# Reordered loads and gate work at the start of an attention stage, and output gates by exp(-o) with one joint reciprocal

## What was changed

The loads are issued in another order (groups 0 and 1, then the rest of the gates, group 2, the output gates of chunk 0, group 3). The scans of phases 1 and 2 are cut into steps that stand behind later weighings; the fp32r splits of these phases, and the copies of sums and state in the first four groups, run on ScalarE. The output gate is exp(-o), computed on ScalarE a group at a time; VectorE takes one reciprocal of (1 + exp(-o)) * max(|den|, 1), and GpSimd multiplies with the numerator. The filler matmuls go from 6 to 9 at the start and from two to one in each of the first four groups.

```diff
     def attention_sp(sp):
-        sp.wait_ge(sem("pads_zero"), 1)
-        load_group(0)
+        for i in range(2):
+            sp.wait_ge(sem("pads_zero"), i + 1)
+            load_group(i)
         load_gate(sp, 0, T, S)
+        sp.wait_ge(sem("pads_zero"), SLOTS)
+        load_group(2)
         load_o(0)
-        sp.wait_ge(sem("pads_zero"), SLOTS)
-        for i in range(1, SLOTS):
-            load_group(i)
+        load_group(3)
...
         def open_out(i):
-            pool.wait_ge(sem("num_scaled"), i + 1)
-            pool.wait_ge(sem("sig_ready"), phase + 1)
-            pool.tensor_tensor(y, scaled_num[i % 2][:, :, :], y, ALU.mult).then_inc(sem("y_ready"), 1)
+            pool.wait_ge(sem("scale_ready"), i + 1)
+            pool.tensor_tensor(y, numden[i % 2][:, :, 0:D], scale[i % 2][:, :, :], ALU.mult).then_inc(sem("y_ready"), 1)
...
     def attention_act(act):
-        def open_gates(phase):
-            act.wait_ge(sem(f"o_in{phase}"), 16)
-            act.activation(o, o, ACT.Sigmoid).then_inc(sem("sig_ready"), 1)
+        def exp_gate(i):
+            act.wait_ge(sem(f"o_in{over_phases(i // B)}"), 16)
+            o = x[:, tile_of(i), :]
+            act.activation(o, o, ACT.Exp, scale=-1.0).then_inc(sem("gate_exp"), 1)
+
+        def copy_first(i):
+            act.wait_ge(sem("sums_ready"), i + 1)
+            if i >= 2:
+                act.wait_ge(sem("y_ready"), i - 1)
+            act.activation(numden[i % 2][:, :, :], ps_intra, ACT.Copy).then_inc(sem("sums_read"), 1)
+            act.wait_ge(sem("share_ready"), i + 1)
+            for a in range(2):
+                rows = slice(LOW * a, LOW * a + D)
+                last = act.activation(state[i][rows, :, a, :], ps_state[rows, :, :], ACT.Copy)
+            last.then_inc(sem("state_ready"), 1)
+
+        def split_gates(p):
+            act.activation(cum_hi[:, lo:hi], gcum[:, lo:hi], ACT.Copy).then_inc(sem("cum_parts"), 1)
+            act.activation(cum_rest[:, lo:hi], gcum[:, lo:hi], ACT.Identity, scale=kind[:, 1:2], bias=sign[:, 3:4]).then_inc(sem("cum_parts"), 1)
+            act.activation(bias_hi[:, lo:hi], gi[:, lo:hi], ACT.Copy).then_inc(sem("bias_parts"), 1)
+            act.activation(bias_rest[:, lo:hi], gi[:, lo:hi], ACT.Identity, scale=kind[:, 3:4], bias=sign[:, 2:3]).then_inc(sem("bias_parts"), 1)
...
         for i in range(NG):
...
-            if i == 0:
-                open_gates(0)
             if i == 1:
+                split_gates(1)
+            exp_gate(i)
+            if i < B:
+                copy_first(i)
             if i == 2:
+                exp_columns(1, bank[5])
+            if i == 5:
+                split_gates(2)
+            if i == 6:
+                exp_columns(2, bank[0])
...
     def attention_pe(pe):
-        keep_busy(pe, 6, bank[7])
+        keep_busy(pe, 9, bank[7])
...
             if i < B:
-                keep_busy(pe, 2, bank[4])
+                keep_busy(pe, 1, bank[4])
             across(i)
+            if i == 6:
+                pe.wait_ge(sem("exp_ready"), 2 * (i + 3))
+                turn_columns(2, bank[0])
             within(i)
             share(i)
...
             if i == 2:
+                spread(i + 2)
+                turn_columns(1, bank[5])
...
     def attention_dve(dve):
         def normalize(i):
             den = numden[i % 2][:, :, D:D1].rearrange("p h a -> p (h a)")
             dve.scalar_tensor_tensor(absden[:, :], den, -1.0, den, ALU.mult, ALU.max).then_inc(sem("absden_ready"), 1)
             dve.tensor_scalar(absden[:, :], absden[:, :], 1.0, None, ALU.max).then_inc(sem("absden_ready"), 1)
-            dve.reciprocal(absden[:, :], absden[:, :]).then_inc(sem("absden_ready"), 1)
+            dve.wait_ge(sem("gate_exp"), i + 1)
             if i >= 2:
                 dve.wait_ge(sem("y_ready"), i - 1)
-            dve.tensor_tensor(scaled_num[i % 2][:, :, :], numden[:, :, 0:D], absden[:, :].unsqueeze(2).to_broadcast([P, H, D]), ALU.mult)\
-               .then_inc(sem("num_scaled"), 1)
+            dve.scalar_tensor_tensor(scale[i % 2][:, :, :], x[:, tile_of(i), :].rearrange("p (h d) -> p h d", d=D), 1.0,
+                                     absden[:, :].unsqueeze(2).to_broadcast([P, H, D]), ALU.add, ALU.mult).then_inc(sem("gate_weighed"), 1)
+            dve.wait_ge(sem("gate_weighed"), i + 1)
+            dve.reciprocal(scale[i % 2][:, :, :], scale[i % 2][:, :, :]).then_inc(sem("scale_ready"), 1)
 
         weigh(0)
-        gates_split(1)
         for i in range(NG):
             if i + 1 < NG:
                 weigh(i + 1)
             if i == 0:
-                gates_scan(2)
...
+                gates_scan(1)
+                shift_bias(1)
+                last_columns(1)
+            if i == 1:
+                rows_of_sums(1)
+                rows_of_biases(1)
+            if i == 2:
+                scan_max(2)
+                add_before(2)
             if i == 3:
-                gates_split(2)
+                shift_input(2)
+                shift_forget(2)
+            if i == 4:
+                scan_sum(2)
+                shift_bias(2)
+                last_columns(2)
+            if i == 6:
+                rows_of_sums(2)
+                rows_of_biases(2)
...
             sums(i)
```

More of the change, by code:

```diff
@@ L82, in pipeline @@
     vw = [put(f"vw{i}", [P, PAIRS, 2, D1], F32) for i in range(2)]
-    scaled = put("scaled", [P, H, D1], F32)
-    numden = put("numden", [P, H, D1], F32)
-    scaled_num = [put(f"scaled_num{i}", [P, H, D], F32) for i in range(2)]
+    numden = [put(f"numden{i}", [P, H, D1], F32) for i in range(2)]
+    scale = [put(f"scale{i}", [P, H, D], F32) for i in range(2)]
     absden = put("absden", [P, H], F32)
@@ L324, in fade_state @@
             pool.wait_ge(sem("state_ready"), i)
-            if i == B:
-                pool.wait_ge(sem("eal_ready"), 1)
+            if i % B == 0 and c in (1, 3):
+                pool.wait_ge(sem("eal_ready"), c // 2 + 1)
             fade = eal[:, c - 1, PAIRS * b:PAIRS * b + PAIRS].unsqueeze(2).unsqueeze(3).to_broadcast([P, PAIRS, 2, D1])
@@ L332, in open_out @@
             g = tile_of(i)
-            phase = over_phases(i // B)
-            pool.wait_ge(sem("num_scaled"), i + 1)
-            pool.wait_ge(sem("sig_ready"), phase + 1)
+            pool.wait_ge(sem("scale_ready"), i + 1)
             y = x[:, g, :].rearrange("p (h d) -> p h d", d=D)
-            pool.tensor_tensor(y, scaled_num[i % 2][:, :, :], y, ALU.mult).then_inc(sem("y_ready"), 1)
+            pool.tensor_tensor(y, numden[i % 2][:, :, 0:D], scale[i % 2][:, :, :], ALU.mult).then_inc(sem("y_ready"), 1)
         def spread_rows(c):
@@ L350, in attention_pool @@
         for i in range(NG):
-            if i == 1:
+            if i == 2:
                 spread_rows(1)
@@ L363, in attention_act @@
     def attention_act(act):
-        def open_gates(phase):
-            lo, hi = PHASES[phase]
-            act.wait_ge(sem(f"o_in{phase}"), 16)
-            o = x[:, :, :].rearrange("p (b c) d -> p b c d", c=NC)[:, :, lo:hi, :]
-            act.activation(o, o, ACT.Sigmoid).then_inc(sem("sig_ready"), 1)
+        def exp_gate(i):
[8 more added lines that the diff above has]
+            act.wait_ge(sem("share_ready"), i + 1)
+            if i == 0:
+                act.wait_ge(sem("state_zero"), B)
+            for a in range(2):
[3 more added lines that the diff above has]
+        def split_gates(p):
+            lo, hi = (c * T for c in PHASES[p])
+            act.wait_ge(sem("kinds"), 3)
+            act.wait_ge(sem("gate_c"), p + 1)
+            act.activation(cum_hi[:, lo:hi], gcum[:, lo:hi], ACT.Copy).then_inc(sem("cum_parts"), 1)
+            act.activation(cum_rest[:, lo:hi], gcum[:, lo:hi], ACT.Identity, scale=kind[:, 1:2], bias=sign[:, 3:4]).then_inc(sem("cum_parts"), 1)
+            act.wait_ge(sem("bias_parts"), 3 * p + 1)
+            act.activation(bias_hi[:, lo:hi], gi[:, lo:hi], ACT.Copy).then_inc(sem("bias_parts"), 1)
+            act.activation(bias_rest[:, lo:hi], gi[:, lo:hi], ACT.Identity, scale=kind[:, 3:4], bias=sign[:, 2:3]).then_inc(sem("bias_parts"), 1)
         def exps(i):
@@ L392, in copy_logits, with exp_columns @@
             act.activation(logT[:, :], ps_logit, ACT.Copy).then_inc(sem("logT_ready"), 1)
+        def exp_columns(phase, src):
+            lo, hi = PHASES[phase]
+            n = hi - lo
+            act.wait_ge(sem("cols_turned"), phase)
+            act.activation(ea[:, lo:hi, :].rearrange("p c (b h) -> p c b h", h=H),
+                           src[:, 0:n * P].rearrange("p (c b k h) -> p c b k h", b=B, k=KINDS, h=H)[:, :, :, 0, :], ACT.Exp)\
+               .then_inc(sem("ea_ready"), 1)
+            act.activation(eal[:, lo - 1:lo + 1, :], src[:, n * P:n * P + BH].rearrange("p (c h) -> p c h", h=BH // 2), ACT.Exp)\
+               .then_inc(sem("eal_ready"), 1)
         load_gate(act, 1, 0, T)
@@ L526, in share, with turn_columns @@
             last.then_inc(sem("share_ready"), 1)
```

(150 more changed lines are left out.)

## The program it belongs to

```python
for t in range(S):
    m_new = np.maximum(f_gate[:, :, t] + m, i_gate[:, :, t])
    f_stab = np.exp(f_gate[:, :, t] + m - m_new)
    i_stab = np.exp(i_gate[:, :, t] - m_new)
    m = m_new
    C = f_stab[:, :, None, None] * C + i_stab[:, :, None, None] * np.einsum('bhd,bhe->bhde', vt, kt)
    n = f_stab[:, :, None] * n + i_stab[:, :, None] * kt
    h_tilde = np.einsum('bhde,bhe->bhd', C, qt)
    nq = np.einsum('bhd,bhd->bh', n, qt)[:, :, None]
    denom = np.maximum(np.abs(nq), 1.0)
    o = 1.0 / (1.0 + np.exp(-o_gate[:, :, t]))
    y[:, :, t] = o * h_tilde / denom
...
x = np.ascontiguousarray(attn_out.transpose(0, 2, 1, 3)).reshape(B * S, H * D)
x = _moe_ref(x=x, **moe_kwargs)            # soft mixture, 8 experts, 320 -> 1024 -> 320
return _moe2_ref(x=x, **moe2_kwargs)       # Sinkhorn-routed mixture, 8 experts over all 3072 rows
```

## Baseline

| what | value |
|---|---|
| median of three runs | 997.21 us (997.01 to 998.16) |
| the profiled execution's own time | 998.44 us |
| its span in the profile | 996.7 us |
| TensorE busy | 978.8 us (98%) |
| VectorE busy | 522.9 us (52%) |
| ScalarE busy | 316.0 us (32%) |
| GpSimd busy | 173.1 us (17%) |
| 18.9 to 34.0 us: TensorE, VectorE busy; granted clock | 9.86 us, 14.84 us; 0.68 |
| 52 to 163 us: TensorE, VectorE busy; granted clock | 110.28 us, 81.83 us; 1.00 |

### Profiler output for the unedited kernel

One profiled execution on the slowest core, in us unless ns is written; L12 is line 12 of the kernel. 1 busy time (PEld: TensorE's weight loads), 2 busy tenths in 40 slices (PEclk: granted clock), 3 DMA queues, 4 the chain that ended last, 5 costly groups with the idle time before them and its releaser, 6 DMA issues.

```text
span 996.7 us, 19103 instructions
## 1 busy us (share of the span) xinstructions
PE 978.8 (98%) x7253; PEld 919.3 (92%) x7253; DVE 522.9 (52%) x1085; ACT 316.0 (32%) x645; POOL 173.1 (17%) x162
## 2 busy tenths in 40 slices
PE   5999999999999999999999999999999999999998
PEld 3688887579899999999999999999999999999997
DVE  4777775336564544544444444454444444444454
ACT  2335222023233333333333333333333333333332
POOL 3377752133004300030002002100300030000000
PEclk7999999999999999999999999999999999999999
DMA  6687769892000100100020002000200020000111
GB/s 172 193 254 211 198 214 332 311 315 76 1 1 16 59 0 0 54 22 0 0 74 0 0 0 74 0 0 0 74 0 0 0 74 0 0 1 21 40 39 60
DMA packets 23677, 71.95 MB, mean 72 GB/s; under 512 B 3600, under 2 KB 7440, under 8 KB 21584
## 3 DMA queue, kind: packets, MB, share of 16 engines
q1 hardware_dynamic: 23344, 70.94, 22.7%
q10 hardware_dynamic: 288, 0.39, 0.1%
HBM read 63.72 MB, written 3.93 MB: 68 GB/s over the span
## 4 chain that ended last, share of the span: by engine, by line
PE 96%; DVE 2%; DMA 1%; issue 0%; POOL 0%; SPq 0%; ACT 0%; DVEq 0%; POOLq 0%
PE bank L776 23%; PE bank L774 23%; PE bank L775 23%; PE bank L764 9%; PE bank L511 4%; PE bank L459 2%; PE bank L503 2%; PE bank L429 1%; PE bank L446 1%; DMA gate<-in_gates 1%; PE bank L1027 1%; PE bank L474 1%; PE bank L987 1%; PE bank L1006 1%; PE bank L524 1%; PE bank L484 1%
## 5 line engine op out<-in xcount | busy, mean ns | idle before, releaser
L788 DVE SCALAR_TENSOR_TENSOR h_lo<-bank,h_hi 128x384 fp32r<-128x384 f32 x512 | 285.4, 558 | 365.6 <-ACT h_hi L783 365.1
L775 PE MATMUL bank<-w_lo,h_hi 128*128 128x320 f32 x1536 | 475.1, 309 | 0.0
L776 PE MATMUL bank<-w_hi,h_lo 128*128 128x320 f32 x1536 | 474.7, 309 | 0.0
L774 PE MATMUL bank<-w_hi,h_hi 128*128 128x320 f32 x1536 | 474.7, 309 | 0.0
L783 ACT ACTIVATE h_hi<-bank 128x384 fp32r<-128x384 f32 x512 | 251.3, 491 | 511.1 <-PE bank L764 511.1
L774 PEld LDWEIGHTS bank<-w_hi,h_hi 128*128 128x128 f32 x1536 | 289.3, 188 | 0.0
L776 PEld LDWEIGHTS bank<-w_hi,h_lo 128*128 128x128 f32 x1536 | 289.2, 188 | 0.0
L775 PEld LDWEIGHTS bank<-w_lo,h_hi 128*128 128x128 f32 x1536 | 288.8, 188 | 0.0
L764 PE MATMUL bank<-cT,a_buf 128*128 (+1 forms) x512 | 174.4, 341 | 0.0
L764 PEld LDWEIGHTS bank<-cT,a_buf 128*128 128x128 f32 x512 | 96.0, 187 | 4.0 <-issue 3.8
L1316 DVE SCALAR_TENSOR_TENSOR acc<-bank,prob,acc 128x320 f32 (+1 forms) x171 | 92.5, 542 | 2.9 <-PE bank L776 2.9
(11 more groups left out here) (175 smaller groups left out, 481.5 us busy)
## 6 DMA issues: line engine op xcount, KB each, us to landing
s_w<-in_s_w SPq DMA_DIRECT2D x8, 1280.0 KB, 7.9
raw<-in_m_w SPq DMA_DIRECT2D x8, 1280.0 KB, 6.0
nat<-in_nat SPq DMA_DIRECT2D x24, 372.0 KB, 4.7
s_w<-in_s_w SPq DMA_DIRECT2D x16, 512.0 KB, 6.3
m_w<-in_m_w SPq DMA_DIRECT2D x8, 1024.0 KB, 15.2
qk<-in_qk_t SPq DMA_DIRECT2D x48, 160.0 KB
out<-acc SPq DMA_DIRECT2D x8, 480.0 KB, 2.8
s_w<-in_s_w SPq DMA_DIRECT2D x8, 256.0 KB, 6.4
```

Source lines behind the costliest of these rows:

```text
L774: pe.matmul(dst, h_hi[j % HBUF][:, cols], w2_hi[par][:, j, :], start=j == 0, stop=False)
L775: pe.matmul(dst, h_hi[j % HBUF][:, cols], w2_lo[par][:, j, :], start=False, stop=False)
L776: last = pe.matmul(dst, h_lo[j % HBUF][:, cols], w2_hi[par][:, j, :], start=False, stop=j == FJ - 1)
L788: dve.scalar_tensor_tensor(h_lo[j % HBUF][:, :], bank[6 + j % 2][:, 0:TB], 0.0, h_hi[j % HBUF][:, :].bitcast(F32), ALU.max, ALU.subtract). ...
```

## A guess before measuring

VectorE was to bound: 6 us ahead at the third weighing, level at group 8, then losing about 0.65 us a group over some 15 groups, about 10 us; TensorE's chain shifts along, plus 8 us: 1005 us, range 998.5 to 1012.

## Measured

Slower: a run takes 2.4% more time than it did.

The kernel after takes 1021.01 us (median of four runs, 1019.50 to 1021.59), the kernel before 997.58 us in the same series: ratio 1.0238, 95% interval 1.0225 to 1.0251. That is 23.4 us slower; 1005 us was forecast, in a range up to 1012 us. The profiled execution took 1021.59 us, with a span of 1019.9 us.

What follows compares the result with a forecast made beforehand.

Steps and rivals of the forecast that it cites:

- Its cost: VectorE's reciprocal over 320 columns instead of 8: estimated 2.15 us, 1.95 us more in every group.
- VectorE, not TensorE, then sets the pace: Over attention, VectorE's group of 6.25 us, with no wait left, exceeds TensorE's 5.54 us, so VectorE bounds.
- The early start: Before attention: earlier group 1 load and later scans start the first weighing near 14.5 us; VectorE 6 us ahead at the third.
- The failed step: VectorE's group in attention: from 4.30 us plus 1.23 us waiting to 6.25 us; with logits about 6.4 against 5.8 us.
- Level at group 8: VectorE against the kernel before: 3 us ahead at group 6, level at group 8, last phase's scans included.
- The last group: Its normalization, ahead of its transposes, becomes 2 us longer, counted within the about 10 us lost by the last normalization.
- The way to the other side: Long reciprocal costs only some 1 us, within VectorE's 1.23 us wait; 8 us saved, near 989 us; chance of faster 0.14.

## Review

### Why the direction was right and the size was not

The main cause of the slower time is the reciprocal of 320 columns on VectorE, 2.15 us in each of the 24 groups. With it cut to 8 columns, and all else of the change left in, the kernel took 991.95 us instead of 1021.01 us; with the new output gate and its long reciprocal alone, and all else as before, it took 1028.65 us. Before the change VectorE waited 24.3 us for TensorE, some 1.3 us in each of 19 groups, so an instruction 1.95 us longer turned it from an engine that waits into the one that sets the pace.

- **Its cost, estimated at 2.15 us from reciprocals of 8 and 32 columns:** right; 24 of them averaged 2153 ns.
- **VectorE, not TensorE, then sets the pace:** right. Between 52 and 163 us VectorE was busy 104.1 of 111 us (81.8 us before), and its waits for TensorE's matmuls fell from 24.3 to 5.4 us. The chain that ended last, TensorE alone before, runs over VectorE up to group 7. From there to group 18 it is mostly on TensorE, three groups of four, in which TensorE makes up for a wait for VectorE; in the fourth it is back on VectorE.
- **The early start:** right up to the third weighing, where VectorE was forecast 6 us ahead and was 6.6 us ahead (29.02 us against 35.63 us). The first weighing moved from 21.45 us to 13.39 us (14.5 forecast), and `within` of group 4 (the matmuls that apply the weights to the values) started 7.9 us earlier (46.45 us against 54.36 us). With the short reciprocal that lead lasted: at group 23 it was still 7.0 us. So it was spent by VectorE's pace, not lost to the new order.
- **The failed step: the length of VectorE's group, which was to become 6.25 us, and with logits 6.4 us on average.** It added 1.95 us to VectorE's group as it stood beside GpSimd before, took every other step as fixed, and had no term for waits on a slower TensorE. Measured were 6.83 us for a plain group, and 6.96 us on average between groups 8 and 20 (83.54 us for 12, by the starts of `within`). Against TensorE's 5.78 us that is 1.18 us lost in a group instead of 0.65 us, 14.2 us in these twelve alone. Between VectorE's weighings of groups 9 and 21 (84.28 us), 3.43 us were waits for slow matmuls; VectorE's own work was the rest, 6.74 us a group.
- **What stood in its place, first part: turns with GpSimd.** GpSimd's mask and its fading of the state now ran just when VectorE was in two steps of the normalization, the maximum with 1 and the gate weighing, and in the plain group these took 0.55 and 0.99 us. With GpSimd's mask and fading cut to a few columns the two averaged 248 and 494 ns instead of 407 and 761 ns, and a plain group took 6.02 us. Why GpSimd's work now met these steps was not tested by itself. The kernel with the cut mask and fading took 1004.1 us, near the 1005 us forecast, but not by the steps of the forecast: between groups 8 and 20 it lost 0.32 us a group, not 0.65 us.
- **Second part: TensorE's clock.** In every fourth group TensorE waits for VectorE to copy the logits, 11.5 us in five waits. After such a wait its matmuls ran partly at 1.2 GHz (`within` of group 12 took 2.96 us instead of 1.98 us, at a mean granted clock of 0.66), and VectorE waited 5.4 us for them, in four waits. With filler matmuls, whose results nothing uses, in the place of these waits the kernel took 1016.8 us, 4.2 us less, though `within` was still slow in three other groups. The two parts overlap: with GpSimd's work cut, VectorE's waits for TensorE fell to 0.9 us as well. So their gains can't be added, and how the loss divides between them stays open.
- **Level at group 8, as forecast:** it was 4.7 us behind (82.17 us against 77.48 us), after being level at group 6, where 3 us ahead had been forecast. This is again the length of VectorE's group. From the weighing of group 4 to that of group 8 VectorE took 32.15 us; with GpSimd's mask and fading cut it took 28.25 us, and group 8 came 1.0 us ahead of the kernel before (76.45 us). A subtraction of the last scan phase, which took 2.25 us (0.55 us before) while GpSimd placed the sums of a chunk (2.21 us from 44.67 us on), was not in the sum either; but it took 2.25 us in the kernel with the cut mask and fading too, so it is not what put the kernel 4.7 us behind.
- **The last group:** its normalization was forecast 2 us longer. At the start of its `within` the kernel was 20.9 us behind, and at the end 23.2 us, by the two spans.

So the loss adds up, by the profiles, from 4.7 us up to group 8 (none forecast), 16.2 us from there to group 23 and 2.3 us in the last normalization. The forecast had about 10 us for the last two together, and took 8 us.

The way to the other side, a reciprocal that costs only 1 us, did not come about; but a kernel with the cheap reciprocal took 991.95 us, near the 989 us named for it.

### What to carry to other kernels

When an instruction on an engine that waits gets longer, compare what it adds with the wait in one period: here 1.95 us against some 1.3 us. A small form in the same trace can give the length of a large one, here from 32 to 320 columns. Where the sum makes another engine the pace, don't carry over the lengths of the rest: here steps that now met GpSimd's work, and matmuls that now came after an idle stretch, got longer. While VectorE still had time to spare, with the short reciprocal, a gate weighing as slow (801 ns) cost nothing. Here one reciprocal over 320 columns was no saving beside one over 8 columns and a multiply.

### What the runs showed of the hardware

The timeline of VectorE and GpSimd together, kernel after, at group 1:

```profile
31.46 1.90 POOL L342 TENSOR_TENSOR cum_of<-m_rows,head_mask 128x1024 fp32r<-128x1024 f32 x1 [0.76 <-DVE a_rows L720]
31.50 1.88 DVE L791 TENSOR_SCALAR absden<-absden 128x8 f32<-128x8 f32 x1
```

A step of 8 columns, 0.17 us by itself, took 1.88 us and ended within 0.02 us of GpSimd's: by these times it did not run more slowly, but stood until the other was through. The Trainium skill says so under "SBUF — State Buffer", section "Who interferes with whom": a VectorE instruction with two SBUF inputs (against a GpSimd instruction that reads SBUF), or in a mode that uses both its ports, and a GpSimd instruction take turns, and whichever comes second waits for the whole of the other. This trace agrees, with the 1.88 us. The step has only one SBUF input, so by that section it would be the second case; the trace does not show the mode. The same section says that an instruction with one SBUF input, outside those modes, does not contend. The reciprocal, which has one, agrees: 2153 ns on average beside the full and beside the cut GpSimd work.

The reciprocal cost (2153 - 203) / 312 = 6.25 ns for each further column from 8 to 320, and (353 - 203) / 24 = 6.25 ns from 8 to 32: the same all the way. The Trainium skill, "VectorE: DVE Perf Modes", section "First, the fixed hardware budget", says that the divide repeats eight times; at the 0.96 GHz under its "Specifications" that would be 8.3 ns a column if each repeat took a cycle, an estimate from that page. The measurement decides: it is 6.25 ns.
